# Attention and two mixtures of experts: the first expert tile takes tokens of batches 0 to 2 only, and its products run behind the last head

**Profile.** The page is one execution under the profiler, slowest core; times in us unless marked ns, Lnnn a source line. Parts: engine busy times, 40 slices in busy tenths (PEclk is TensorE's granted clock), DMA queues, the critical chain, the costliest instruction groups (busy, mean ns, idle before and its releaser), DMA issues.

```text
span 903.6 us, 16352 instructions
## 1 busy us (share of the span) xinstructions
PE 862.4 (95%) x5025; PEld 709.3 (79%) x5026; DVE 575.3 (64%) x1723; ACT 403.8 (45%) x708; POOL 293.9 (33%) x459
## 2 busy tenths in 40 slices
PE   6999999999997899999999999969999999999995
PEld 5788777777776788888888888858888888888884
DVE  7777888888876576757487767536652264425643
ACT  2455645646652553535265535205551254324541
POOL 7344455345435422233133222222122121122120
PEclk7999999999999999999999999989999999999998
DMA  4334444544522854334265544306652162516100
GB/s 133 95 103 128 128 123 131 152 141 126 169 63 72 296 172 170 124 129 160 98 206 172 169 156 136 113 26 227 217 187 95 35 226 69 189 41 223 46 26 23
DMA packets 59244, 119.63 MB, mean 132 GB/s; under 512 B 11934, under 2 KB 20638, under 8 KB 59204
## 3 DMA queue, kind: packets, MB, share of 16 engines
q1 hardware_dynamic: 49620, 96.93, 33.2%
q0 software_dynamic: 9440, 22.18, 7.5%
q10 hardware_dynamic: 144, 0.04, 0.0%
HBM read 104.13 MB, written 17.99 MB: 135 GB/s over the span
## 4 chain that ended last, share of the span: by engine, by line
PE 80%; DVE 11%; DMA 3%; issue 3%; SPq 1%; POOL 1%; ACT 0%; POOLq 0%; DVEq 0%; ACTq 0%
PE ps L636 27%; PE ps L607 26%; PE ps L445 8%; PE ps L432 5%; PE ps L440 4%; DVE ps L868 3%; PE ps L450 2%; PE ps L403 2%; PE ps L415 2%; PE ps L416 1%; PE ps L404 1%; DVE kA L840 1%; DMA k_raw<-in_k 1%; DVE kA L828 1%; DVE hot L1029 1%
## 5 line engine op out<-in xcount | busy, mean ns | idle before, releaser
L1089 DVE TENSOR_TENSOR wlo<-stage,whi 128x1024 fp32r<-128x1024 f32 x136 | 160.0, 1221 | 31.8 <-ACT whi L703 30.3
L703 ACT CAST whi<-stage 128x1024 fp32r<-128x1024 f32 x136 | 133.6, 1057 | 0.0
L768 ACT ACTIVATE h_s<-ps 128x512 f32<-128x512 f32 x44 | 26.3, 598 | 219.9 <-PE ps L607 219.9
L432 PE MATMUL ps<-probT,v_s 128*65 128x448 f32 (+4 forms) x384 | 103.3, 391 | 3.5 <-POOL probT L1299 3.4
L636 PE MATMUL ps<-whi,hT_hi 128*128 128x512 f32 x352 | 99.5, 404 | 0.0
L636 PE MATMUL ps<-whi,hT_lo 128*128 128x512 f32 x352 | 99.1, 403 | 0.0
L607 PE MATMUL ps<-whi,xT_hi 128*128 128x512 f32 x352 | 94.9, 392 | 3.0 <-DVE xT_lo L1195 3.0
L607 PE MATMUL ps<-whi,xT_lo 128*128 128x512 f32 x352 | 95.2, 392 | 0.0
L636 PE MATMUL ps<-wlo,hT_hi 128*128 128x512 f32 x352 | 95.0, 392 | 0.0
L607 PE MATMUL ps<-wlo,xT_hi 128*128 128x512 f32 x352 | 94.9, 392 | 0.0
L868 DVE CUSTOM_DVE_ANT_0 ps<-ps,maskf 128x576 f32<-128x576 f32 (+4 forms) x160 | 75.3, 510 | 20.6 <-PE ps L404 19.2
(11 more groups left out here) (223 smaller groups left out, 1626.6 us busy)
## 6 DMA issues: line engine op xcount, KB each, us to landing
stage<-in_moe_w SPq DMA_DIRECT2D x128, 512.0 KB, 4.3
q_raw<-in_q SPq DMA_DIRECT2D x64, 144.0 KB, 3.0
k_raw<-in_k SPq DMA_DIRECT2D x64, 144.0 KB, 3.1
v_s<-in_v SPq DMA_DIRECT2D x32, 162.5 KB, 2.3
x<-o_rows SPq DMA_DIRECT2D x8, 512.0 KB, 3.9
kB<-cum_hl SPq DMA_DIRECT2D x64, 2.2 KB, 1.7
table<-entry POOLq DMA_INDIRECT x44, 2.5
table<-tinit SPq DMA_DIRECT2D x2, 288.0 KB
```

The costliest lines, as they stand in the source:

```text
L432: mm = pe.matmul(ps[0:D + 1, OT_AT + lo:OT_AT + hi], v_s[h % 3][:, t, :], probT[:, col:col + hi - lo], start=(t == 0), stop=(t == QT - 1 o ...
L703: act.copy(whi[b][:, c, :], stage[:, c, :]).then_inc(w_hi[c], 1)
L768: act.activation(h_s[:, 0:512], h_ps[0], ACT.Relu).then_inc(h_relu[0], 1)
L1089: dve.tensor_tensor(wlo[b][:, c, :], stage[:, c, :], whi[b][:, c, :].bitcast(F32), ALU.subtract).then_inc(w_lo[c], 1)
```

**Old kernel.**

| | before |
|---|---|
| median of 3 runs | 909.42 us (907.18 to 910.24) |
| span of the profiled execution | 903.6 us |
| PE busy | 862.4 us (95%) |
| PEld busy | 709.3 us (79%) |
| DVE busy | 575.3 us (64%) |
| ACT busy | 403.8 us (45%) |
| POOL busy | 293.9 us (33%) |
| chain that ended last | PE 80%, DVE 11%, DMA 3%, issue 3% |

**Reference program.**

```python
# q, k, v (4, 8, 576, 64), f (4, 8, 576), all float32
scores = matmul(q, k.T) / sqrt(D)
cum = cumsum(log(clip(f, 1e-4, 1)), axis=-1)
scores = where(causal, -1e9, scores + cum[..., :, None] - cum[..., None, :])
attn = softmax(scores)
x = matmul(attn, v)                      # as rows (2304, 512)

# first mixture: router by cosine with expert_emb (8, 512) over tau; second: x @ w_gate (512, 8)
expert_idx = argmax(logits, axis=1)
gate_w = softmax(logits)[arange(N), expert_idx]
for e in range(8):
    mask = expert_idx == e
    out[mask] = gate_w[mask, None] * (maximum(x[mask] @ w1[e], 0) @ w2[e])
```

**Modification.** The first tile of expert 0 is filled with tokens of batches 0 to 2 (if there are fewer than 128, the ranks of later tokens skip the rest; `reserve`, for experts 0 and 1). Its rows are gathered and turned beside the last head; its products, with two banks for the turned values, stand between the routing steps of batch 3. The fillers (`warm_up`) there are taken out. The loop over tiles starts with expert 0's second tile and counts one tile less for this expert. Expert 1's weights are loaded from the last heads on. Inside every tile the turning of the next rows goes behind the first half of the w2 products, GpSimd stores y of the tile that has just ended ahead of the next gather, and the entries are stored ahead of y. The diff, cut:

```diff
+    EARLY = 2
+    LATE = (B - 1) * QT
...
+        NEXT_AT = {HEADS - 7: (0, 1), HEADS - 6: (2,), HEADS - 5: (3,), HEADS - 4: (4,), HEADS - 3: (5,), HEADS - 1: (6,)}
...
+                if h in NEXT_AT:
+                    load_weights(0, 1, 1, chunks=NEXT_AT[h])
...
-            sp.wait_ge(xg_in, 16)
-            load_weights(0, 1, 1)
-            sp.wait_ge(g_ent_out, 16 * GT)
+            def load_columns(tile, e, s, done):
+
+                sp.dma_start(tile[:, 4 * s.start:4 * s.stop].rearrange("p (s c) -> p s c", c=4),
+                             tab[0][e * TOK:(e + 1) * TOK, :].rearrange("(p s) c -> p s c", p=P)[:, s, :]).then_inc(done, 16)
+
+            sp.wait_ge(g_ent_out, 16 * LATE)
+            load_columns(ent_tab[1], 1, slice(0, 1), second_in)
+            load_weights(0, 1, 1, chunks=(CH - 1,))
+            sp.wait_ge(second_in, 16)
+            sp.sem_inc(second_rows, 1)
             sp.wait_ge(first_rows, 2)
-            sp.dma_start(ent_tab[0][:, 8:].rearrange("p (s c) -> p s c", c=4),
-                         tab[0][0:TOK, :].rearrange("(p s) c -> p s c", p=P)[:, 2:, :]).then_inc(first_tab_in, 16)
+            sp.wait_ge(g_ent_last, 16 * QT)
+            load_columns(ent_first, 0, slice(2, SPP), first_tab_in)
+            load_columns(ent_tab[1], 1, slice(1, SPP), second_in)
+            load_columns(ent_tab[0], 2, slice(0, SPP), third_in)
             sp.wait_ge(first_tab_in, 16)
-            sp.sem_inc(first_rows, 16)
+            sp.wait_ge(first_rows, 3)
+            sp.sem_inc(first_rows, SPP)
+            sp.wait_ge(second_in, 32)
+            sp.sem_inc(second_rows, SPP)
...
+                if h == HEADS - 2:
+                    pe.wait_ge(first_read, B - 1)
...
+                else:
+                    pe.wait_ge(first_in, 16)
+                    turn_rows(xg, x1st_ps).then_inc(x_turned, 1)
...
-                if h % H == 7 and h > H:
+                if h % H == 7 and H < h < HEADS - 1:
                     pe.wait_ge(norm_done, h)
                     pe.wait_ge(vals_done, h // H)
                     first_slots(h // H - 1, range(2), 0, 6)
-
+                if h == HEADS - 3:
+                    pe.wait_ge(norm_done, h)
+                    pe.wait_ge(hot_done, 2 * (B - 1))
+                    first_slots(B - 2, range(2), 0, 3)
+                    pe.wait_ge(sum_done, B - 1)
+                    counts(0, rk_ps[:, 0:E])
+
+            def products1(hf, x, w, wi):
+
+                for c in range(DC):
+                    mm = pe.matmul(h_ps[hf], x[:, c * P:(c + 1) * P], w1_sl(w, c, hf * 512, 512),
+                                   start=(wi == 0 and c == 0), stop=(wi == 2 and c == DC - 1))
+                return mm
+
+            def products2(hf, h, w, first=False, last=False):
+
+                for kk in range(4 * hf, 4 * hf + 4):
+                    mm = pe.matmul(y_ps, h[:, kk * P:(kk + 1) * P], w2_sl(w, kk), start=(first and kk == 4 * hf),
+                                   stop=(last and kk == 4 * hf + 3))
+                return mm
+
+            for c in range(DC):
+                pe.wait_ge(w_lo[c], 1)
+            pe.wait_ge(x_hi, 1)
+            pe.wait_ge(x_lo, 1)
+            products1(0, xT_hi, whi[0], 0)
             pe.wait_ge(ot_done, HEADS)
-            pe.wait_ge(first_read, B - 1)
             pe.wait_ge(norm_done, HEADS - 1)
             back(HEADS - 1)
-            warm_up(WARM_UP)
+            products1(0, xT_hi, wlo[0], 1)
+            products1(0, xT_lo, whi[0], 2).then_inc(h_done[0], 1)
+            products1(1, xT_hi, whi[0], 0)
+            pe.wait_ge(vals_done, B - 1)
+            pe.wait_ge(norm_done, HEADS)
+            first_slots(B - 2, range(2), 3, 6)
             g_ranks(B - 1)
-
-            pe.sem_inc(r_turned, 1)
-
-            def counts(m):
-                pe.matmul(rt_ct, onesb[:], scum[m][:], start=True, stop=True).then_inc(cnt_done, 1)
-
+            products1(1, xT_hi, wlo[0], 1)
+            products1(1, xT_lo, whi[0], 2).then_inc(h_done[1], 1)
+            pe.wait_ge(h_relu[0], 1)
+            turn_rows(h_s[:, 0:512], hT1st_ps[0]).then_inc(h_turned[0], 1)
             pe.wait_ge(sum_done, B)
-            counts(0)
-            warm_up(WARM_UP // 2)
+            counts(0, rt_ct)
             pe.wait_ge(hot_done, 2 * B - 1)
-            first_slots(B - 1, range(1), 0, 3)
-            warm_up(WARM_UP // 2)
+            first_slots(B - 1, range(1, 2), 0, 3)
+            pe.wait_ge(h_relu[1], 1)
+            turn_rows(h_s[:, 512:1024], hT1st_ps[1]).then_inc(h_turned[1], 1)
+            for c in range(DC, CH):
+                pe.wait_ge(w_lo[c], 1)
+            pe.wait_ge(h_hi[0], 1)
+            products2(0, hT_hi, whi[0], first=True)
+            products2(0, hT_hi, wlo[0])
+            pe.wait_ge(h_hi[1], 1)
+            products2(1, hT_hi, whi[0])
+            products2(1, hT_hi, wlo[0])
+            pe.wait_ge(h_lo[0], 1)
+            products2(0, hT_lo, whi[0])
+            pe.wait_ge(h_lo[1], 1)
+            products2(1, hT_lo, whi[0], last=True).then_inc(y_done, 1)
+            pe.wait_ge(xg_in, 16)
+            turn_rows(xg, x_ps).then_inc(x_turned, 1)
+            pe.wait_ge(first_read, B)
             pe.wait_ge(vals_done, B)
-            first_slots(B - 1, range(1), 3, 6)
-            first_slots(B - 1, range(1, 2), 0, 6)
-
-            tile = Counter(pe, "pe_tile", 1)
+            first_slots(B - 1, range(1, 2), 3, 6)
+            pe.sem_inc(r_turned, 2)
+            pe.sem_inc(logits_done, 1)
+            pe.sem_inc(rank_done, 1)
+
+            tile = Counter(pe, "pe_tile", 2)
...
-                            pe.wait_ge(xg_in, tile.get(16, 16 + 16 * m))
-                            turn_rows(xg, x_ps).then_inc(x_turned, 1)
-                            yr = tile.get(1, 1 + 2 * m)
-                            pe.wait_ge(y_ready, yr)
+                            pe.wait_ge(y_ready, tile.get(1, m))
...
+                                if hf == 0:
+                                    pe.wait_ge(xg_in, tile.get(16, 16 + 16 * m))
+                                    turn_rows(xg, x_ps).then_inc(x_turned, 1)
...
+                if h == HEADS - 1:
+                    act.wait_ge(x_turned, 2)
+                    act.copy(xT_hi[:], x1st_ps).then_inc(x_hi, 1)
...
+            keep_ot(HEADS - 1)
             act.wait_ge(norm_done, HEADS - 1)
-            g_square(B - 1, 0, DM - D)
-            keep_ot(HEADS - 1)
-            for t in range(1, QT):
+            for t in range(3):
+                g_square(B - 1, t, DM - D)
+            relu(0)
+            for t in range(3, QT):
                 g_square(B - 1, t, DM - D)
             act.wait_ge(norm_done, HEADS)
             act.activation(sq_j[:], o_rows[(B - 1) % 2][:, :, DM - D:DM], ACT.Square).then_inc(sq_last, 1)
+            relu(1)
+            turned_hi(0)
+            turned_hi(1)
             route_exp(B, B - 1)
-            act.sem_inc(rT_ready, 1)
-
-            tile = Counter(act, "act_tile", 1)
+            act.wait_ge(x_turned, 3)
+            act.copy(xT_hi[:], x_ps).then_inc(x_hi, 1)
+            act.sem_inc(rT_ready, 2)
+            act.wait_ge(x1_last, 64)
...
+            def add_tokens():
+
+                dve.wait_ge(first_done, B - 1)
+                dve.wait_ge(cnt_done, 1)
+                link(dve.tensor_tensor(firsts[:, :, 0:3], firsts[:, :, 0:3], first_ps[:, :, 0:3], ALU.add))
+
+            def reserve():
+
+                link(dve.tensor_scalar(short[:], rk_ps[0:1, 0:EARLY], -1.0, float(P), ALU.mult, ALU.add))
+                link(dve.scalar_tensor_tensor(out=scum[0][0:1, 0:EARLY], in0=short[:], scalar=0.0,
+                                              in1=scum[0][0:1, 0:EARLY], op0=ALU.max, op1=ALU.add))
+                dve.sem_inc(first_read, 1)
+
+            def first_tokens(f, ent, rows):
...
+                if hh == 6 and b == B - 1:
+                    add_tokens()
+                    reserve()
+                    first_tokens(firsts[:, 0, :], ent_first[:, 0:4], ent_first[:, 0:1])
+                    dve.sem_inc(first_rows, 1)
+                    dve.memset(ent_first[:, 4:5], OOB)
...
+                else:
+                    dve.wait_ge(x_hi, 1)
+                    dve.tensor_tensor(xT_lo[:], x1st_ps, xT_hi[:].bitcast(F32), ALU.subtract).then_inc(x_lo, 1)
...
+            read_ranks(B - 1)
+            place_batch(B - 1)
+            key_batch(B - 1)
+            hot_batch(1)
             dve.wait_ge(ssq_done, B)
             dve.wait_ge(sq_last, 1)
             link(dve.tensor_reduce(ssq_b[:], sq_j[:], AX.X, ALU.add))
-            link(dve.tensor_tensor(ssq[:, LAST:GT], ssq[:, LAST:GT], ssq_b[:], ALU.add))
+            link(dve.tensor_tensor(ssq[:, LATE:GT], ssq[:, LATE:GT], ssq_b[:], ALU.add))
             dve.sem_inc(ssq_done, 1)
-            read_ranks(B - 1)
-            place_batch(B - 1)
-            key_batch(B - 1)
-            hot_batch(0)
+            dve.wait_ge(first_done, B + 1)
```

(195 more changed lines are left out.)

75 lines of the change are left out of this document (29 added, 46 removed).

**After the run.** Slower: a run takes 4.4% more time than it did.

The changed kernel takes 947.88 us (947.22 to 948.60, 4 runs), the kernel before 909.45 us beside it: the ratio is 1.044, with a 95% interval of 1.0417 to 1.0463. It is 38 us slower.

| stretch (us of span) | before | after | difference |
|---|---|---|---|
| start to expert 1's first products | 325.74 | 323.58 | -2.2 |
| from there to the first products of the second mixture | 282.45 | 297.33 | +14.9 |
| from there to the end of the span | 295.41 | 324.79 | +29.4 |

A forecast was written before the change was run, and what follows sets the result against it. Between the last head and the first tile, TensorE was taken to wait on VectorE's routing chain. Gain -18.6, weights wait +6.8, clock +1.5, routing in the last two heads +1.0: -9.3 us, so 900.1 us, range 893.5 to 905.5.

The forecast's parts named there:

- the first tile behind the last head: Expert 0's first tile fills TensorE from 274.5 on; second tile's products start near 293.3 instead of 311.91, 18.6 us gained.
- the gather's slack: In the loop's tiles, with y's store ahead of the next gather on GpSimd: 1 to 3 us per tile expected.
- strongest way to the other side: GpSimd's y store ahead of the next gather: rows 0.5 us late in 40 tiles would cost 20 us, about 920 us.
- 1.5 us for the clock: TensorE idle time while expert 1 waits for its weights: granted clock of 0.82, 1.5 us more.
- the wait on expert 1's weights: At expert 0's last tile, expert 1 waits for all eight split chunks: 6.8 us of TensorE idle time.
- what the second tile gives back besides: Behind the second tile's start: 6.8 us for expert 1's weights and 1.5 us for the clock given back.

**Why the prediction was wrong.**

The prediction was 900.1 us, 9 us faster; the kernel took 947.9, 38 us slower. The main cause is the new order of GpSimd's work in the loops over tiles: the gather of the next rows is issued only after y of the tile that has just ended is stored, and in eleven tiles the rows then come too late. With only that undone the kernel took 916.35 us, 31.5 us less. The second cause is the place where the next rows are turned: with that undone too it took 906.33 us, another 10.0 us less. The two together, put into the kernel before with nothing else, made it 42.7 us slower (952.14 us). What is left of the change then, the first tile behind the last head, comes to 3 us by the medians, and these aren't clear of nothing (ratio to before 0.9978, interval 0.9952 to 1.0004).

- **Failed step: the gather's slack.** The prediction named this danger as its strongest way to the other side (rows 0.5 us late in 40 tiles, about 920 us) and put it aside with "slack of 1 to 3 us per tile". In most tiles that slack was there: the rows landed 0.5 to 3.1 us before TensorE needed them. It is not a constant of the tile, though. The kernel before already showed 3.3 to 6.0 us from issue to landing in its trace, but there it didn't matter, since its gather was issued most of a tile ahead (8.8 us before the need in the second mixture). In the changed kernel one gather was issued at 345.71, 4.9 us before the need, landed 7.0 us after issue, and stopped TensorE for 2.13 us; the next one took 3.5 us and stopped nothing. What differs is the traffic: in the 3.5 us after issue the DMA share was 0.95 in the first case (273 GB/s) and 0.28 in the other (76 GB/s). Every stop of the loops had a share of 0.71 or more there, and no gather with less than 0.70 stopped TensorE (four with 0.70 to 0.82 didn't either). And in some tiles the issue itself was late, as what stands ahead of the gather on GpSimd, y's store and the load of the next expert's table, took longer there: two gathers landed 4.6 and 3.4 us after issue, but were issued only 2.5 and 1.5 us before the need instead of 4.3 to 5.6, and stopped TensorE for 2.09 and 1.95 us. So it is not 0.5 us in 40 tiles but 1.4 to 3.0 us in 11, all while the next expert's weights are loading.
- **Missed: a stop costs more than its idle time.** After 2.13 us of idle time the granted clock was 0.50 for 3.3 us, and the tile took 17.8 us instead of 13.9: 3.9 us for 2.1. The clock fell behind seven of the eleven stops. Behind the other four it stayed at 1.00, and they cost 0.2 us more than their idle time. The six stops of the second mixture, 12.6 us idle, lengthened their tiles by 2.0 to 4.5 us each, 20 us in all. The prediction charged 1.5 us for the clock once, at one place.
- **Missed: the late turning costs by itself.** It took away the 0.5 us of work that lay between the two halves of h. TensorE then waited 0.34 us for the second relu in 23 tiles of the second mixture, and these took 12.8 us instead of 12.4. In the first mixture y is turned at this place too, and the tiles grew by 0.1 us alone.
- **Right: the first tile behind the last head.** The second tile's products were forecast at 293.3 and started at 294.80, 17.1 us earlier than before instead of 18.6. The routing of the last batch does leave TensorE that much time.
- **Right: the wait on expert 1's weights**, forecast at 6.8 us and measured at 7.61. Its cause, that VectorE's last splits end after the only tile left for them, holds too: they ended at 322.3 and the products began at 323.58. It can't be had back by their order alone. With the three last splits moved ahead of y, in the kernel with both changes in the loops undone, the wait was still 4.75 us and the kernel 3.1 us faster (903.28 instead of 906.33 us), since VectorE had five chunks to split when the tile was nearly over.
- **Mis-sized: what the second tile gives back besides.** Behind the start of that tile the prediction had 8.3 us given back, 6.8 for the weights and 1.5 for the clock, and nothing for the gather. Measured at expert 1's second tile it is 17.5 us: beside the 7.61 us on the weights, 2.95 us on the gather for expert 1's first tile, which comes behind the five table stores of the last batch on GpSimd, and slow products at 294.8, 310.1 and 323.6. The last twelve of these alone took 5.2 us instead of 2.7. So of 17.1 us gained, 2.2 were left at expert 1's first products and nothing at its second tile (339.94, before 339.57). The 9.3 us that were forecast had been spent before the loops' new order cost anything.

That the late landings come from the weight loads is read from the traces, in that the two coincide; no run took the loads away. No run either had the new order on GpSimd without the late turning, so the 31.5 us of the store are known only with the late turning, and the 10.0 us of the turning only with the old order on GpSimd. With both changes in the loops undone, expert 1's second tile began at 342.69, 3.1 us later than in the kernel before (339.57), and the tiles behind it were 0.1 us shorter each (266.9 us from there to the second mixture, before 268.6). So the 3 us that this kernel is ahead by the medians don't come from the place where the first tile was moved. Why its tiles are shorter stays unexplained.

**What to carry to other kernels.**

When a transfer moves behind something else in a queue, don't subtract its median duration from the time that is left: take the longest landing that the trace shows, ask what else is on the DMA engines at that point, and how late the issue itself can come. Where TensorE is the bound, an idle microsecond in a tile can cost nearly two, where the clock falls behind it; a few rare stops outweigh one gain at a seam. And work moved ahead of a loop leaves the loop one tile less in which to prepare the next weights, so the freed time is first spent there.

**What the runs showed of the hardware.**

- The length of a stop alone didn't tell whether TensorE's clock fell behind it. In the changed kernel it stayed at 1.00 after 1.94 us of idle time and was 0.50 after 1.95 us. In the kernel before with both changes in the loops and nothing else, it stayed at 1.00 after 2.15 us (the products at 682.74 to 685.98), and fell after 2.06 us (0.58 from 780.20 to 783.30).
- The four-element copy of an entry on GpSimd took 1.30 us at 343.51 instead of 0.20, while VectorE split weights (two inputs from SBUF) from 343.55 on. The Trainium skill, "GPSIMD Engine Reference", section 1, says that the two engines share their interfaces to SBUF and get into each other's way with VectorE instructions that have two inputs there; this trace agrees, and here it put the gather 1.1 us further back.
- The gather's span on GpSimd was 1.15 us where its rows landed 7.0 us after issue. The Trainium skill, "Perfetto Trace Analysis", section "DMA Instruction — SWDGE (GPSIMD)", says that such a span ends when the descriptors have been generated, and not with the data; the trace agrees. Whoever had read the gather's time from GpSimd's timeline would have missed the stop altogether.
